# First upward MLP blocks issued among the attention's last tiles, and the last head's scaling and rounding moved behind the first MLP blocks

### What does this kernel compute?

```python
# attention over 2 x 8 heads of 768 tokens, 64 wide
mask   = q_bucket[:, :, :, None] == k_bucket[:, :, None, :]   # buckets: signs of q@proj, k@proj
scores = np.where(mask, q @ k.T / 8, -1e9)
attn   = softmax(scores)
x      = (attn @ v)                      # -> 1536 tokens x 512
# MLP with a rational activation, 512 -> 2048 -> 512
h = x @ w_in
P = a[0] + a[1]*h + a[2]*h**2 + a[3]*h**3
Q = 1 + abs(b[0])*abs(h) + abs(b[1])*h**2
x = (P / (Q + 1e-6)) @ w_out
# top-1 mixture of 8 experts, 512 -> 1024 -> 512
e   = argmax(x @ w_gate)
out = softmax(x @ w_gate)[e] * sigmoid(x @ w_output_gate)[e] * (relu(x @ w1[e]) @ w2[e])
```

### Which lines change?

The first two upward blocks are issued before and after the attention's last full step, and the third behind the products with V. ScalarE takes the hidden values of block 0 before it copies the transposed probabilities of the tile before the last; VectorE takes those of block 0 before the last tile's copy. The last head's scaling stands behind `g_lo` of block 1 on GpSimd, its rounding behind the hidden values of block 3 on ScalarE and behind `g_lo` of block 2 on GpSimd; the rounding of the head before it moves from block 0 to block 1. Two blocks of `w_out` are split ahead instead of four, and two steps split two blocks each.

```diff
-        AHEAD = 4
+        AHEAD = 2
+        WOUT_AT = [(2,), (3,), (4, 5), (6,), (7,), (8,), (9,), (10,), (11, 12), (13,), (14,), (15,)]
 # TensorE
-            for c in range(STEPS):
+            for c in range(STEPS - 1):
                 step(PAIRS - 1, c)
...
-            step(PAIRS, 0)
-            pe.wait_ge(win_lo_made, PIECES)
             for par in range(2):
                 pe.wait_ge(x_out[par], 16 * START + 32 * (PAIRS // NB))
+            pe.wait_ge(win_lo_made, 2)
+            pe.wait_ge(exped, STEPS * PAIRS - 1)
             mlp_up(0, 0)
+            step(PAIRS - 1, STEPS - 1)
+            mlp_up(0, 1)
+            step(PAIRS, 0)
             step(PAIRS, 2)
-            mlp_up(0, 1)
+            pe.wait_ge(win_lo_made, PIECES)
             mlp_up(0, 2)
 # ScalarE
-            for c in range(STEPS):
+            for c in range(STEPS - 1):
                 step(PAIRS - 1, c)
...
-            act.wait_ge(scored, QT * HEADS)
-            hi_of_wout(0)
-            step(PAIRS, 0)
-            for f in range(1, AHEAD):
-                hi_of_wout(f)
...
-                if not (first and f < 1):
+                if not (first and f == 1):
                     first_inverse(*((g, f - 1) if f >= 1 else (g - 1, NF - 1)))
+                if first and f == 1:
+                    step(PAIRS, 2)
                 from_hidden(g, f)
                 if first:
-                    if f == 0:
-                        step(PAIRS, 2)
+                    if f == 1:
                         x_hi(PAIRS - 1, 0)
-                    if f == 1:
+                    if f == 3:
                         x_hi(PAIRS - 1, 1)
-                    if f + AHEAD == 9:
+                    if 9 in WOUT_AT[f]:
                         for par in range(2):
                             act.wait_ge(x_out[par], 16 * START + 32 * PAIRS)
-                    if f + AHEAD < NF:
-                        hi_of_wout(f + AHEAD)
+                    for b in WOUT_AT[f]:
+                        hi_of_wout(b)
...
-            for f in range(TAIL):
+            exp_scores(PAIRS - 1, STEPS - 1)
+            from_hidden(0, 0)
+            copy_probs(PAIRS - 1, STEPS - 2)
+            for f in range(AHEAD):
+                hi_of_wout(f)
+            first_inverse(0, 0)
+            step(PAIRS, 0)
+            for b in WOUT_AT[0]:
+                hi_of_wout(b)
+            for f in range(1, TAIL):
                 mlp_step(0, f, first=True)
 # VectorE
-            step(PAIRS, 0)
-            step(PAIRS, 1)
...
-                if first and f + AHEAD < NF:
-                    lo_of_wout(f + AHEAD)
+                if first:
+                    for b in WOUT_AT[f]:
+                        lo_of_wout(b)
...
+            from_hidden(0, 0)
             for f in range(AHEAD):
                 lo_of_wout(f)
-            for f in range(TAIL):
+            step(PAIRS, 0)
+            step(PAIRS, 1)
+            for b in WOUT_AT[0]:
+                lo_of_wout(b)
+            for f in range(1, TAIL):
                 mlp_step(0, f, first=True)
 # GpSimd
-            scale_x(PAIRS - 1, 1)
...
             for f in range(NF):
                 lo_of_g(0, f, first=True)
-                if f == 0:
+                if f == 1:
+                    scale_x(PAIRS - 1, 1)
+                if f == 2:
                     lo_of_x(PAIRS - 1, 1)
```

More of the change, by code:

```diff
@@ L252, in fused_kernel @@
         TAIL = 12
-        AHEAD = 4
+        AHEAD = 2
+        WOUT_AT = [(2,), (3,), (4, 5), (6,), (7,), (8,), (9,), (10,), (11, 12), (13,), (14,), (15,)]
+        assert len(WOUT_AT) == TAIL and AHEAD + sum(map(len, WOUT_AT)) == NF
         SPARE = 4096
```

### Where does the old version spend its time?

One profiled execution on the slowest core, in us unless ns is written; L12 is line 12 of the kernel. 1 busy time (PEld: TensorE's weight loads), 2 busy tenths in 40 slices (PEclk: granted clock), 3 DMA queues, 4 the chain that ended last, 5 costly groups with the idle time before them and its releaser, 6 DMA issues.

```text
span 815.3 us, 16573 instructions
## 1 busy us (share of the span) xinstructions
PE 782.3 (96%) x5050; PEld 676.1 (83%) x5050; DVE 660.7 (81%) x1101; ACT 589.7 (72%) x1046; POOL 345.6 (42%) x319
## 2 busy tenths in 40 slices
PE   7999999999999899999999999986999999999995
PEld 6888888888888799999999999975888888888884
DVE  5777777777777899787797878757999999999982
ACT  5666766766766887767676776642898988988873
POOL 5365565564542322222222222212356765575452
PEclk9999999999999899999999999998999999999998
DMA  5677786786777000100000010055781113416930
GB/s 131 141 153 158 165 178 150 166 184 145 160 199 192 20 1 1 39 1 1 13 26 0 0 39 0 0 176 173 259 295 52 40 50 127 156 45 221 368 125 1
DMA packets 75237, 88.64 MB, mean 109 GB/s; under 512 B 34356, under 2 KB 51460, under 8 KB 75205
## 3 DMA queue, kind: packets, MB, share of 16 engines
q1 hardware_dynamic: 72004, 80.11, 36.5%
q0 software_dynamic: 3040, 8.13, 3.1%
q10 hardware_dynamic: 160, 0.00, 0.0%
HBM read 108.82 MB, written 8.18 MB: 143 GB/s over the span
## 4 chain that ended last, share of the span: by engine, by line
PE 87%; DVE 4%; DMA 3%; issue 2%; ACT 1%; POOL 1%; SPq 0%; DVEq 0%; POOLq 0%
PE ps_s L597 16%; PE ps_t L765 13%; PE ps_s L742 13%; PE ps_t L615 10%; PE ps_o L524 8%; PE ps_t L510 7%; PE ps_o L615 5%; PE ps_s L495 4%; PE ps_s L497 3%; PE ps_s L751 2%; PE ps_p L473 1%; PE ps_p L480 1%; DMA scale_row<-row_inverse_scratch 1%; DVE mask_st L1033 1%; PE ps_o L729 1%
## 5 line engine op out<-in xcount | busy, mean ns | idle before, releaser
L1479 POOL TENSOR_TENSOR g_lo<-num_b,g_hi 128x384 fp32r<-128x384 f32 x64 | 65.6, 1024 | 208.4 <-ACT g_hi L891 113.8
L597 PE MATMUL ps_s<-xT,win_hi 128*128 (+1 forms) x512 | 133.1, 340 | 0.0
L1038 DVE TENSOR_REDUCE row_max<-ps_s 128x1 f32<-128x768 f32 x96 | 90.9, 947 | 44.9 <-PE ps_s L497 44.8
L1315 DVE TENSOR_TENSOR w_lo<-w_raw,w_hi 128x1024 fp32r<-128x1024 f32 x76 | 125.1, 1702 | 2.6 <-ACT w_hi L949 0.8
L809 ACT ACTIVATE probs<-ps_s,exp_bias,exp_scale 128x768 f32<-128x768 f32 x96 | 95.5, 994 | 9.0 <-DVE exp_bias L1050 8.9
L597 PEld LDWEIGHTS ps_s<-xT,win_hi 128*128 128x128 f32 x512 | 92.9, 189 | 3.9 <-issue 0.3
L815 ACT ACTIVATE probsT<-ps_t 128x384 f32<-128x384 f32 x96 | 47.3, 493 | 59.7 <-PE ps_t L510 59.7
L597 PE MATMUL ps_s<-xT,win_lo 128*128 (+1 forms) x256 | 86.3, 337 | 0.0
L510 PE MATMUL ps_t<-ident,probs 128*128 128x128 f32 x576 | 80.3, 276 | 1.0 <-DVE probsT L1064 1.0
L524 PE MATMUL ps_o<-probsT,v_raw 128*64 128x128 f32 x1152 | 76.3, 277 | 1.9 <-DVE probsT L1064 1.9
L949 ACT ACTIVATE w_hi<-w_raw 128x1024 fp32r<-128x1024 f32 x76 | 76.5, 1062 | 1.6 <-DMA w_raw<-in_moe_w_dram 1.6
(11 more groups left out here) (210 smaller groups left out, 1979.7 us busy)
## 6 DMA issues: line engine op xcount, KB each, us to landing
w_raw<-in_moe_w_dram SPq DMA_DIRECT2D x152, 512.0 KB
xT<-x_st SPq DMA_DIRECT2D x32, 192.0 KB, 3.9
scale_row<-row_inverse_scratch SPq DMA_DIRECT2D x32, 191.8 KB, 3.8
win_raw<-in_moe_w_in_dram SPq DMA_DIRECT2D x16, 256.0 KB, 3.9
wout_raw<-in_moe_w_out_dram SPq DMA_DIRECT2D x16, 256.0 KB, 5.1
qk_raw<-in_q_dram SPq DMA_DIRECT2D x16, 192.0 KB, 3.3
qk_raw<-in_k_dram SPq DMA_DIRECT2D x16, 192.0 KB, 3.8
v_raw<-in_v_dram SPq DMA_DIRECT2D x16, 192.0 KB, 3.2
```

Of the source, the lines that this page charges most:

```text
L597: mm = pe.matmul(h_bank[f % 4], a[w], xT[:, c, blocks, l, :], start=(c == 0 and n == 0), stop=(c == CD - 1 and n == 2))
L1038: dve.tensor_reduce(row_max[:, c:c + 1], ps_s[c % 2][:, :, 0:HALF], AX.XY, ALU.max).then_inc(maxed, 1)
L1315: dve.tensor_tensor(w1_lo[par][:, c, :], w1_raw[:, c, :], w1_hi[par][:, c, :].bitcast(F32), ALU.subtract).then_inc(w1_lo_made, 1)
```

### How fast was the old version?

| | |
|---|---|
| time, median of 3 | 815.67 us (815.17 to 816.12) |
| profiled execution: its time | 817.22 us |
| profiled execution: its span | 815.3 us |
| TensorE matmul busy | 782.3 us (96%) |
| VectorE busy | 660.7 us (81%) |
| ScalarE busy | 589.7 us (72%) |
| GpSimd busy | 345.6 us (42%) |
| chain that ended last, share of TensorE | 87% |

### Did it help?

Change in run time: -0.52%.

The changed kernel takes 812.57 us (median of 9 runs, 812.0 to 813.7). In the same comparison the kernel before takes 817.42 us (9 runs, 815.17 to 820.26). The ratio on record is 0.9948 with a 95% interval of 0.9931 to 0.9965, so the gain is 0.52%, between 0.35% and 0.69%; the two medians alone give 0.9941.

A forecast was written before the change was run, and what follows sets the result against it. TensorE was taken to set the pace, its gaps lying on the path to the end. Of 1.30 + 0.41 + 3.68 + 2.40 = 7.79 us, after 0.6, 0.7 (partly hidden) and 0.3 back, 6.2 stay: 809.5 us, range 808.2 to 812.0.

The forecast's parts named there:

- The wait and the clock behind it: TensorE ahead of the first downward block: its 3.68 us wait and 2.40 us at the lower clock behind it go.
- Filling the waits at the last tiles: TensorE's waits of 1.30 and 0.41 us for VectorE's copies of transposed probabilities go, filled by two upward blocks.
- What comes back: New waits: 0.6 us before the last products with V, about 0.7 at the first downward block, 0.3 at block 2.
- the double split at block 2: ScalarE's and VectorE's double rounding of output weights at block 2 costs an estimated 0.3 us, half of a rounding.
- The net in the stretch: On TensorE's path through last tiles and first MLP blocks: at most 7.79 us go, some comes back, 6.2 us left.
- The base: Time of the kernel before from which the gain was taken: 815.67 us, less 6.2, giving 809.5 us.
- The way to slower: GpSimd's g_lo of block 0 behind head 14's rounding: first downward block 2 us later, about 818 us; chance slower 0.02.

### Why the direction was right and the time was missed

The main cause of the gain is the place of the last head's rounding on ScalarE and of its scaling on GpSimd. Before, both stood ahead of the two parts of block 0 of the MLP (`g_hi` and `g_lo`), the scaling waited for a row of inverses that went through memory, and TensorE stood still for 3.68 us and then ran its next blocks at the lower clock. With only this place changed the kernel took 813.12 us against 817.81, ratio 0.9935 (0.9919 to 0.9952). The whole change came out at 0.9948 (0.9931 to 0.9965). The intervals overlap.

The forecast was 815.67 us less 6.2, so 809.5; measured were 812.57. The step that cost the forecast most is its base: over nine runs the kernel before has a median of 817.42 us, and 1.75 of the 3.07 us are that. The other 1.3 us are gain that did not show in the time; the term of the sum that was mis-sized is the price of the work that moved in beside VectorE, 1.35 us where 0.3 was put.

**The wait and the clock behind it: right.** The forecast was that 3.68 us of waiting and 2.40 us at the lower clock go. The wait fell to 0.65 us, the two blocks behind it to 4.24 us from 6.59, and the granted clock stayed at 1.00 where it had fallen to 0.50. The Trainium skill, page "TensorE: Matmul & The Clock Gate", section "What's actually happening", gives two levels, 1.2 GHz after idling and 2.4 GHz when busy; the trace agrees, with 0.50 and 1.00 of full speed on either side.

**Filling the waits at the last tiles: right as a term, but worth nothing alone.** The forecast counted 1.30 and 0.41 us there. They went. But with the early upward blocks kept and the last head's scaling and rounding put back to their old places, the time was 818.31 us, ratio 1.0013 (0.9996 to 1.0030): the inverses were stored 9.13 us after the last scores and not 7.06, and the wait for the first downward block grew from 3.68 to 7.25 us. Only once that wait is off the path do the early blocks show: TensorE's way from the last score matmuls to downward block 3 takes 29.04 us with the whole change and 30.55 with the last head moved alone. The times of the two kernels, 812.57 and 813.12 us, do not separate this 1.5 us.

**What comes back: mis-sized.** The forecast gave 0.6 us for a wait ahead of the last products with V, 0.7 us for the first downward block and 0.3 us for the double split at block 2, the step in which ScalarE and VectorE split two blocks of `w_out`. Measured in the profile: none, 0.65 us, and 1.35 us (blocks 1 to 3 took 9.72 us, before 8.37). The first was absent by luck: in the profiles of three variants with the early upward blocks it was 0.64, 0.86 and 1.09 us, by the traces depending on which of VectorE's operations GpSimd's scaling of the head before the last fell beside. The last term is the wrong one. It took the double split for an addition to two queues and did not see that GpSimd's scaling and subtraction for the last head now run beside VectorE, in the steps where VectorE is full. VectorE's two splits took 2.57 us beside them and its first product of a division 1.37 us. With GpSimd's two operations left out these took 1.55 and 0.60 us, and blocks 1 to 3 took 8.38 us: all of the 1.35 us went. With the double split alone removed, the wait at block 2 went and 0.33 us at block 3 stayed. The price stood in the trace of before: there the same product took 1.46 us beside GpSimd's subtraction and 0.60 us in the next block. The Trainium skill, page "SBUF — State Buffer", section "Who interferes with whom", states that a VectorE instruction with two SBUF inputs contends with a GpSimd instruction that reads SBUF; the trace agrees, with 1.37 against 0.60 us.

**The net in the stretch: nearly right; outside it: not foreseen.** The net forecast was 6.2 us. From the last scores to block 3 the profiles show 35.05 us before and 29.04 after, 6.0 us less. With the second and third profile of the kernel before as the base it is 5.1 and 6.1 us, because in the second blocks 0 to 1 took 5.81 us, in the first 6.59 and in the third 6.71. Of the 6.0 us, 4.9 us are left in the spans. The changed kernel's profile has its last scores 0.36 us later and waits 0.87 us longer for the first gather of the experts (4.88 against 4.01 us). Three profiles of the kernel before differ by 1.03 us at the first place and by 1.04 at the second, so a single pair of profiles can't lay these 1.2 us on the change. Three variants with the last head moved, two of them the changed kernel but for one edit, waited 4.12, 3.85 and 4.04 us for that gather, which speaks for chance. Shown it is not.

**The base: wrong.** The 809.5 us were taken as 815.67 less 6.2, with a range up to 812.0. The base was the median of three runs that agreed within 1 us (815.17 to 816.12), while the profiled execution had taken 817.22. Over all runs on record the kernel before lay between 814.31 and 820.26 us, with medians of 817.42 and 817.81. From 817.42, 6.2 us less would have been 811.2, inside the range and 1.4 us below the measured 812.57. So some 1.75 us of the miss of 3.07 are the base, and about 1.3 us are gain that the time does not show; of the profiles' stretch, by the first base, only 0.2 us of the 6.2 are missing.

**The way to slower: did not occur.** It had GpSimd's low part of the first block stand behind the rounding of the head before the last, which would start the first downward block 2 us later. GpSimd did take them in this order, but the first downward block began at 264.43 us, 4.65 us earlier than before.

What stays open: what made the kernel before spread over 6 us. In its three profiles, which differ by 1.6 us only, the scale rows did not; start, gather and the clock behind the gather differed by about 1 us each. That the wait of 0.6 to 1.1 us ahead of the last products with V comes from GpSimd's scaling beside VectorE is read from the traces and was not tried by itself.

### What carries over to other kernels?

When an in-order engine stands at an operation that waits for a trip through memory, put the work that the next stage needs ahead of it first; here filling the waits upstream of that trip alone only lengthened the wait for it, from 3.68 to 7.25 us. Before moving GpSimd work into a stage, look whether VectorE is full there with operations on two SBUF inputs, and charge the move with what they slow down (1.37 us instead of 0.60 for one product here). And take a forecast's base from all executions at hand, the profiled one too, when the forecast gain is about as large as their spread.

### What did the runs show of the hardware beyond that?

A wait that lowers the granted clock does not cost the same each time: the same two blocks of the kernel before took 6.59, 5.81 and 6.71 us in three executions, with 4.19 us at full clock. In the second the granted clock was still 0.97 in the last microsecond of the 3.53 us of waiting (269 to 270), where the first had fallen to 0.67 from 267 to 268 and to 0.50 behind that; in all three TensorE was back at full clock between 273 and 275 us. Nor does one and the same wait always lower it: all eight profiles have a wait of 2.04 to 2.06 us at the end of the MLP, near 535 to 544 us, and in one of them alone, with GpSimd's work on the last head left out, the granted clock was 0.50 behind it, and the way from there to the next wait took 11.10 us and not 9.51 to 9.53. Two operations beside each other were slow on both sides: GpSimd's scaling of the last head took 1.67 us beside VectorE's two splits, which took 2.57 us and not 1.55, and 1.19 us in the kernel before, where VectorE had nothing to do at that time.
